# The head stage's triangular inverse: T of its first two levels made by vector transposes instead of tile products

## What was changed

At levels 0 and 1 the products for T and ScalarE's copies of them are left out. Instead VectorE transposes the copied f16 Tt into T, right ahead of the `grow` of the next level and the same half. Levels 2 to 4 are as before; the wait on `t1_done`, which guards `ops`, moves from level 0 to level 2, and the first `turn` of a chunk waits until the chunk before has read T. Per chunk, 4 groups of 16 block products and 4 copies on ScalarE go, and 4 transposes on VectorE come.

```diff
--- before.py
+++ after.py
@@ -95,7 +95,7 @@
     k_in = ring("k_in"); v_in = ring("v_in"); kq_in = ring("kq_in")
     ksq_done = sem("ksq_done"); kss_done = sem("kss_done"); root_done = sem("root_done"); norm_done = sem("norm_done"); kinv_done = sem("kinv_done"); br_done = sem("br_done"); coef_done = sem("coef_done"); vn_done = sem("vn_done")
     gp_mm = sem2("gp_mm"); bank_read = sem2("bank_read"); a_done = sem2("a_done"); cm_done = sem2("cm_done"); hi_done = sem2("hi_done"); lo_done = sem2("lo_done")
-    b_mm = sem2("b_mm"); v0_done = sem2("v0_done"); t0_done = sem2("t0_done")
+    b_mm = sem2("b_mm"); v0_done = sem2("v0_done"); t0_done = sem2("t0_done"); turn_done = sem2("turn_done")
     p_mm = sem2("p_mm"); v_done = sem2("v_done"); tt_mm = sem2("tt_mm"); t_mm = sem2("t_mm"); tt_cp = sem2("tt_cp"); t_cp = sem2("t_cp")
     e_mm = sem2("e_mm"); e_cp = sem2("e_cp"); c_mm = sem2("c_mm"); t1_done = sem2("t1_done")
     ks_mm = sem2("ks_mm"); r_done = sem2("r_done"); u_mm = sem2("u_mm"); u_cp = sem2("u_cp"); s_mm = sem2("s_mm"); s_done = sem2("s_done"); y_mm = sem2("y_mm");
@@ -240,7 +240,7 @@
             act.wait_ge(tt_mm[h], n * NL + l + 1)
             act.activation(Tt[h][:], pb[h], ACT.Copy).then_inc(tt_cp[h], 1)
         def t_copy(n, l, h):
-            act.wait_ge(t_mm[h], n * NL + l + 1)
+            act.wait_ge(t_mm[h], n * (NL - 2) + l - 1)
             act.activation(T[h][:], pa[h], ACT.Copy).then_inc(t_cp[h], 1)
         def u_copy(m, b, h):
             act.wait_ge(u_mm[h], m + 1)
@@ -262,14 +262,12 @@
         def body(n, b, rnd, par):
             m, bm = n - 1, (b - 1) % NBUF
             chain = not I(n, 1); more = left(n, 1)
-            for h in range(2):
-                tt_copy(n, 0, h); t_copy(n, 0, h)
+            for h in range(2): tt_copy(n, 0, h)
             if not more: next(late)
             if chain: u_copy(m, bm, 0)
-            tt_copy(n, 1, 0); t_copy(n, 1, 0)
+            tt_copy(n, 1, 0)
             tt_copy(n, 1, 1)
             if chain: u_copy(m, bm, 1)
-            t_copy(n, 1, 1)
             if more: high(n + 1, 1 - par, 0)
             else: next(late)
             for h in range(2):
@@ -333,6 +331,11 @@
             dve.wait_ge(p_mm[h], n * NL + l + 1)
             if I(n, 1): dve.wait_ge(v_preset, 2 * (NL + 1))
             dve.copy_predicated(V[h][:, l + 1], mask(l + 1), pb[h]).then_inc(v_done[h], 1)
+        def turn(n, l, h):
+
+            dve.wait_ge(tt_cp[h], n * NL + l + 1)
+            if l == 0: dve.wait_ge(c_mm[h], n)
+            dve.transpose(T[h][:], Tt[h][:]).then_inc(turn_done[h], 1)
         def residue(n, h):
 
             dve.wait_ge(e_mm[h], n + 1)
@@ -374,10 +377,14 @@
                 grow(n, 0, h)
             if more:
                 for q in range(2): matrix(n + 1, nb, 0, q)
-            for h in range(2): grow(n, 1, h)
+            for h in range(2):
+                turn(n, 0, h)
+                grow(n, 1, h)
             if more: matrix(n + 1, nb, 1, 0)
             else: next(late)
-            for h in range(2): grow(n, 2, h)
+            for h in range(2):
+                turn(n, 1, h)
+                grow(n, 2, h)
             if more: matrix(n + 1, nb, 1, 1)
             else: next(late)
             if chain: state(m, bm, 0)
@@ -436,12 +443,14 @@
             pe.wait_ge(v_done[h], n * NL + l + 1)
             if l == 0:
                 pe.wait_ge(t0_done[h], n + 1)
-                pe.wait_ge(t1_done[h], n)
+            elif l <= 2:
+                pe.wait_ge(turn_done[h], n * 2 + l)
+                if l == 2: pe.wait_ge(t1_done[h], n)
             else:
-                pe.wait_ge(t_cp[h], n * NL + l)
+                pe.wait_ge(t_cp[h], n * (NL - 2) + l - 2)
             old = T0[h] if l == 0 else T[h]
             blocks(pb[h], old, V[h][:, l + 1]).then_inc(tt_mm[h], 1)
-            blocks(pa[h], V[h][:, l + 1], old).then_inc(t_mm[h], 1)
+            if l > 1: blocks(pa[h], V[h][:, l + 1], old).then_inc(t_mm[h], 1)
         def newton_e(n, par, h):
 
             pe.wait_ge(tt_cp[h], (n + 1) * NL)
@@ -454,7 +463,7 @@
         def newton_c(n, h):
 
             pe.wait_ge(e_cp[h], n + 1)
-            pe.wait_ge(t_cp[h], (n + 1) * NL)
+            pe.wait_ge(t_cp[h], (n + 1) * (NL - 2))
             blocks(pa[h], T[h], E[h]).then_inc(c_mm[h], 1)
         def chain_ks(m, b, h):
```

## The program it belongs to

```python
k_n = k / (np.linalg.norm(k, axis=-1, keepdims=True) + 1e-06)
state = np.zeros((B, H, D, D))                    # B, H, S, D = 4, 8, 768, 48
for t in range(S):
    kt, vt, bt = k_n[:, :, t], v[:, :, t], beta[:, :, t, None]
    y[:, :, t] = np.einsum('bhd,bhde->bhe', q[:, :, t], state)
    v_old = np.einsum('bhde,bhd->bhe', state, kt)
    state = state + bt[:, :, :, None] * np.einsum('bhd,bhe->bhde', kt, vt - v_old)
x = moe(y.transpose(0, 2, 1, 3).reshape(B * S, H * D))   # gated MLP
out = moe2(x)                                            # routed experts
```

## Where the time went without the edit

| what | value |
|---|---|
| profiled execution, its span | 1159.3 us, 1157.4 us |
| head stage, roughly | first 350 us of the span |
| busy in 180 to 240 us: PE, DVE, ACT, POOL | 54.21, 48.91, 34.86, 23.43 of 60 us |
| granted PE clock in 180 to 240 us, mean of the span | 1.00, 0.97 |
| `grow` on DVE (L335), `state` on DVE (L355) | 0.685 us each, 0.554 us each (two per half) |
| `matrix` on DVE (L321 and two of L323) | 0.423 us and 2 x 0.417 us per call |
| square sums on DVE (L303) | 0.934 us |

### Its profile

One profiled execution on the slowest core, in us unless ns is written; L12 is line 12 of the kernel. 1 busy time (PEld: TensorE's weight loads), 2 busy tenths in 40 slices (PEclk: granted clock), 3 DMA queues, 4 the chain that ended last, 5 costly groups with the idle time before them and its releaser, 6 DMA issues.

```text
span 1157.4 us, 30585 instructions
## 1 busy us (share of the span) xinstructions
PE 1050.6 (91%) x13328; PEld 937.1 (81%) x13328; DVE 595.9 (51%) x1095; ACT 432.0 (37%) x725; POOL 368.8 (32%) x322
## 2 busy tenths in 40 slices
PE   3888898998999899999999999999439999999995
PEld 3788787887898688888888888888428898888884
DVE  6778787886774525426235244253414544444421
ACT  4656665655655422222213222223113333224320
POOL 5433343342232222331422423313331334234221
PEclk9989999998989999999999999999759999999998
DMA  6222332334234203100100100000043442234100
GB/s 177 72 73 73 79 86 73 79 85 144 54 94 132 62 21 136 20 8 28 28 28 8 21 28 1 1 28 1 28 159 114 158 155 89 87 136 160 52 16 25
DMA packets 41458, 81.56 MB, mean 70 GB/s; under 512 B 9239, under 2 KB 29479, under 8 KB 41313
## 3 DMA queue, kind: packets, MB, share of 16 engines
q1 hardware_dynamic: 36464, 68.60, 20.2%
q0 software_dynamic: 4864, 11.04, 2.7%
HBM read 65.43 MB, written 15.95 MB: 70 GB/s over the span
## 4 chain that ended last, share of the span: by engine, by line
PE 84%; issue 5%; DVE 3%; DMA 3%; ACT 2%; POOL 1%; SPq 1%; POOLq 0%; DVEq 0%
PE ops L1065 12%; PE gps L1049 12%; PE vps L1049 12%; PE vps L1129 12%; PE ops L1119 11%; PE gps L419 3%; PE vps L409 3%; PE ops L405 3%; PE vps L405 3%; PE ops L492 2%; PE ops L475 2%; PE ops L466 2%; PE ops L483 1%; PE vps L452 1%; PE gps L1112 1%
## 5 line engine op out<-in xcount | busy, mean ns | idle before, releaser
L763 POOL TENSOR_TENSOR hl<-hf,hh 128x512 fp32r<-128x512 f32 x72 | 97.2, 1349 | 311.2 <-ACT hh L842 311.2
L1049 PE MATMUL vps<-XT,WG 128*128 128x512 f32 x648 | 160.5, 392 | 4.0 <-DVE xt L886 4.0
L1049 PE MATMUL gps<-XT,WG 128*128 128x512 f32 x648 | 162.6, 395 | 1.6 <-POOL XT L752 1.6
L1049 PEld LDWEIGHTS vps<-XT,WG 128*128 128x128 f32 x648 | 122.6, 189 | 30.1 <-issue 4.4
L1049 PEld LDWEIGHTS gps<-XT,WG 128*128 128x128 f32 x648 | 119.4, 188 | 23.1 <-POOL XT L752 1.7
L975 DVE TENSOR_TENSOR gs<-gps,sig 128x512 f32<-128x512 f32 x72 | 49.7, 691 | 161.8 <-ACT sig L835 161.8
L1065 PE MATMUL ops<-WO,hh 128*128 128x400 f32 x576 | 117.4, 345 | 3.0 <-POOL hl L763 3.0
L1065 PEld LDWEIGHTS ops<-WO,hh 128*128 128x128 f32 x576 | 105.4, 188 | 9.9 <-POOL hl L763 4.5
L241 ACT ACTIVATE Tt<-vps 128x512 f16<-128x512 f32 x120 | 71.6, 597 | 110.6 <-PE vps L405 107.6
L842 ACT ACTIVATE hh<-hf 128x512 fp32r<-128x512 f32 x72 | 45.5, 632 | 162.9 <-DVE hf L979 162.9
L1030 DVE SCALAR_TENSOR_TENSOR h2l<-vps,h2h 128x512 fp32r<-128x512 f32 x64 | 44.2, 691 | 114.3 <-ACT h2h L869 114.3
(11 more groups left out here) (155 smaller groups left out, 1999.8 us busy)
## 6 DMA issues: line engine op xcount, KB each, us to landing
raw<-in_w_experts SPq DMA_DIRECT2D x32, 768.0 KB, 5.9
kvraw<-in_k SPq DMA_DIRECT2D x24, 192.0 KB, 2.4
KQ<-in_k_feat SPq DMA_DIRECT2D x24, 192.0 KB, 3.0
KQ<-in_q_feat SPq DMA_DIRECT2D x24, 192.0 KB, 3.5
kvraw<-in_v SPq DMA_DIRECT2D x24, 192.0 KB, 2.7
x<-Y SPq DMA_DIRECT2D x48, 96.0 KB, 2.3
xr<-x SPq DMA_DIRECT2D x24, 192.0 KB, 2.5
x<-yo SPq DMA_DIRECT2D x6, 768.0 KB, 3.5
```

Source lines behind the costliest of these rows:

```text
L763: pool.tensor_tensor(hl[:, f % 2], hf[:, f % 2], hh[:, f % 2], ALU.subtract).then_inc(hl_done, 1)
L1049: mm = pe.matmul(out, WG[:, f // 4, 2 * lo + which, k*512+(f%4)*128:k*512+(f%4+1)*128], X[:, par, k], start=(k == 0 and i == 0), stop=(k = ...
```

## Measured

New time over old: 0.9892, so faster.

The changed kernel takes 1144.88 us (median of 4 runs, 1143.83 to 1145.64) against 1156.25 us before: 11.4 us less, a ratio of 0.9892 (95% interval 0.9864 to 0.9921). Both profiled executions lie near their medians: 1159.3 us before (span 1157.4 us) and 1145.64 us after (span 1143.8 us).

The account below looks back on a forecast made before the run. TensorE was taken to set the head stage's pace, VectorE second. A shorter way of 0.3 us and 0.2 us less issue per chunk, over 12 chunks, gave 6 us: 1150 us predicted, range 1142 to 1160.

Parts of the forecast that it names:

- the 6 us of the sum: Head stage: shorter way and less issue time, together 0.5 us a chunk, times 12 chunks, a gain of 6 us.
- the issue term: TensorE in the head stage: some 9% fewer instructions take as much off issue time, 0.2 of 2.6 us per chunk.
- VectorE's queue: Second grow of level 0 to grow of level 4: 16 us of work without a gap, transposes filling VectorE's idle time.
- TensorE's wait of up to 1 us a chunk for V: Head stage: TensorE, ahead by up to 1 us, waits for V at levels 2 and 3.
- The rest of the chunk: From the grow of level 4 on, TensorE no longer trails, so the way is shorter by about 0.3 us per chunk.
- The products' 15 us: Removed groups at levels 0 and 1: 0.31 us each, 1.24 us per chunk, 15 us over 12 chunks at most.
- ScalarE's copies: Four copies of 597 ns leave mostly waiting ScalarE; they help only where a Tt copy ends late, as in 0.53 us.
- The way to 1162 us: Head stage: grows behind transposes delay level_t by 0.7 us, VectorE pushes chunks back 0.5 us; slower by over 0.5%: chance 0.16.

## Afterwards

### Why the prediction was right in its direction and range, and half the size

The forecast was faster, at 1150 us with 1142 to 1160; it is 1144.9 us. The gain of 11.4 us is about twice the 6 us of the sum.

- **The main cause of the gain: TensorE ran short of instructions in the head stage, and the change takes 1536 of them away.** They are 6 of 105 packets of 256 instructions. Before, in nine chunks, TensorE stood still for over 0.3 us at 35 of 58 packet borders, 30.5 us in all, each time until 1.20 to 1.61 us after a packet had landed; after, at 11 of 53, 8.9 us. In the profile this is the "issue" time: 23.0 us before, 6.6 us after, while the nine chunks shrank by 15.9 us. With the products put back on top of the change, read by nobody and copied by nobody, the kernel took 1.0023 of the time before: the whole gain was gone, and issue was 16.4 us again. With about the same time on TensorE in two wide products, 4 instructions instead of 32, it took 0.9953 and issue was 2.3 us. So of what the products cost, between a third and a half is the time that they hold TensorE and the rest their number, as far as these times can split it (1149.16 us with the change alone, 1153.85 us with the wide products, 1163.05 us with the block products, in one set of runs; the ratios' intervals just overlap). The nine chunks add up to the same: issue 16.4 us less, busy time 7.0 less (some 2 of it from a higher granted clock in one chunk), waits for Tt 1.3 less, waits for V 9.1 more, together 15.6 of the 15.9 us.
- **The step that failed is the size of the issue term.** The prediction gave it 9% of 2.6 us a chunk, 0.2 us, as if every stop shrank in proportion to the instructions. It measured 23.0 - 6.6 = 16.4 us in nine chunks, 1.8 us a chunk. (128 of 1634 instructions are 8%, not 9; it changes nothing.) The stops didn't shrink in proportion. Not all of the 16.4 us is the lower count, though: with the transposes left out as well, at the same count, issue was 13.1 us and 22 borders had a stop, 18.1 us in all. So the count took some 10 us from issue in nine chunks (23.0 to 13.1), 1.1 us a chunk and still five times the forecast, and the other 6.5 us turned into waits for V, which hold TensorE up while the next packet lands. In the kernel before, a packet was taken every 4.2 us on average. Half a packet less per chunk (128 instructions) is 2.1 us at that rate; a chunk at the full clock with loads became 1.9 us shorter (26.2 to 24.3 us on average).
- **VectorE's queue: right, and a little too long.** 16 us without a gap were forecast from the second `grow` of level 0 to that of level 4; in the chunk whose second `grow` starts at 123.66 us it was 15.1 us, VectorE being busy 23.04 of 23.87 us. TensorE's wait of up to 1 us a chunk for V came as forecast, 9.1 us in nine chunks, though from level 1 on and not from level 2. These waits are the price of the transposes: with the transposes left out the kernel took 0.9813 of the time before, 9 to 10 us less than with them (1139.02 us beside 1149.16 us in one set of runs), and not the 34 us that they last.
- **The rest of the chunk: the way was shorter by 2.1 us, not by 0.3.** From the `grow` of level 4 to the second `grow` of the next chunk it was 10.92 us before (173.39 to 184.31) and 8.80 us after (138.72 to 147.52). In the first lie two issue stops of 1.13 and 0.36 us, both at a packet border, which the prediction had left in place.
- **The products' 15 us as the most that they alone can give** (four groups of 0.31 us a chunk) is near what putting them back cost (1.3%, 15 us), but by luck: that cost is their time on TensorE and their number together. TensorE's busy time in nine chunks fell by 7.0 us.
- **ScalarE's copies: they matter little, as far as the traces show.** The waits for Tt fell from 1.3 us to none in nine chunks, which is what the prediction left to them. No run took the copies out alone: with the products back and the copies still out the kernel was no faster than before, but it had the transposes to pay for as well.
- **The way to 1162 us didn't come** (VectorE as the bound, pushing every chunk back by 0.5 us), as VectorE's queue now takes about as long (23.9 us a chunk) as TensorE's did in the one undisturbed chunk before (23.70 us, with a DMA share of 0.10, where the change gained nothing), while the other chunks before at the full clock took 25.0 to 27.7 us.
- **Given back:** of 16.8 us at the end of the head stage, 13.6 us reach the end of the span in the two profiled executions. In the next part TensorE waits 2.09 us at 359.63 us behind a weight that its DMA delivers late; it wasn't tried to move that load.

The Trainium skill, "Runtime: NRT & Kernel Launch", section "Instruction fetch mechanics", says that instructions come in 16 KiB blocks of 256 and that the cost of crossing a block's border is mostly hidden. By the block size the traces agree (1536 instructions, 6 packets of 16 KiB); by the cost they don't here: 30.5 us of stops at borders in nine chunks. The measurement decides.

### What to carry to other kernels

Where TensorE's work consists of many small products, count its instructions, not only its time: a removed group of products is worth its share of the instruction packets too, and "issue" in the chain of waits need not shrink in proportion: here, with 8% fewer instructions, the stops at packet borders fell from 35 to 22 without the transposes' waits and to 11 with them. Look where the stops lie (every 256th instruction) before you take them as a fixed share. Moving work to a second engine paid here up to the point where that engine's queue is as long as the first one's; it is about there now (busy 23.04 of 23.87 us), so another transpose per chunk would likely have to be paid for on VectorE; that wasn't tried.

### What was not expected of the hardware

- TensorE took an instruction packet of 256 every 4.1 to 4.3 us on average in this stage, in seven kernels with 1506 to 1764 instructions a chunk. That is the supply's own pace only where it stops at most borders: in the kernel before, two successive borders with a stop lie 4.06 us apart (median of 21). With the change, VectorE's queue has as much part in it; single distances go down to 3.3 us. The DMA of a packet takes 0.9 to 1.7 us, and the next one starts 2.3 us after its end at the earliest. In the kernel before, the next packet starts 1.36 us behind a border with a stop, takes 1.12 us, and the next border is passed 1.45 us after its landing (medians, 3.9 us together); that this chain sets the pace isn't shown. Nor is what the traffic of data beside it does: the chunk with a DMA share of 0.10 took 23.70 us before the change, those with 0.30 to 0.33 took 25.0 to 27.7 us, but with the products put back it took 25.75 us at a share of 0.09, no less than its neighbours, and no run changed the traffic alone.
- 16 block products of 64x64 by 8 columns held TensorE 0.33 us, those by 64 columns 0.31 us in one place and 0.35 us in the median: an eighth of the columns saved nothing here.
- With 32 narrow products per place most chunks ran at a granted clock of 0.78 to 0.94, with 16 two of nine (0.82 and 0.89), with the two wide products one of nine (0.94).
